# Last inverse-transform pieces placed among the first unit's products, single-pass bank preparation, one half of each stage result evacuated by VectorE

**Profiler page.** One profiled execution on the slowest core, in us unless ns is written; L12 is line 12 of the kernel. 1 busy time (PEld: TensorE's weight loads), 2 busy tenths in 40 slices (PEclk: granted clock), 3 DMA queues, 4 the chain that ended last, 5 costly groups with the idle time before them and its releaser, 6 DMA issues.

```text
span 1122.5 us, 13359 instructions
## 1 busy us (share of the span) xinstructions
PE 1109.4 (99%) x4842; PEld 890.1 (79%) x4842; DVE 733.0 (65%) x900; ACT 761.5 (68%) x1125; POOL 291.3 (26%) x228
## 2 busy tenths in 40 slices
PE   8999899999999999999999999999999999999998
PEld 4666678888888888888888888888888888888886
DVE  6777367566566667566677776666666666665665
ACT  0221588888888888888899766666665666665654
POOL 4876411102102102111269731111111120120000
PEclk9999999999999999999999999999999999999999
DMA  9887300100200200200311200200200101000000
GB/s 256 279 256 226 114 1 1 67 8 1 74 1 1 74 1 1 74 1 1 112 38 57 93 1 1 74 1 1 74 1 24 51 1 37 38 1 1 37 1 37
DMA packets 31185, 59.30 MB, mean 53 GB/s; under 512 B 3600, under 2 KB 19856, under 8 KB 31120
## 3 DMA queue, kind: packets, MB, share of 16 engines
q1 hardware_dynamic: 24784, 48.10, 13.2%
q10 hardware_dynamic: 6336, 10.36, 2.7%
HBM read 39.94 MB, written 18.51 MB: 52 GB/s over the span
## 4 chain that ended last, share of the span: by engine, by line
PE 88%; ACT 6%; DVE 4%; issue 2%; DMA 1%; POOL 0%; ACTq 0%
PE ps L384 41%; PE ps L373 12%; PE ps L375 12%; PE ps L374 12%; PE ps L337 3%; PE ps L312 2%; PE ps L328 2%; PE ps L329 2%; PE ps L320 2%; ACT e L491 2%; DVE e L611 2%; ACT e L493 1%; ACT ystage L485 1%; DMA f_ring<-f_dev 1%; ACT w_hi L467 1%
## 5 line engine op out<-in xcount | busy, mean ns | idle before, releaser
L616 DVE TENSOR_TENSOR g_lo<-e,g_hi 128x502 fp32r<-128x502 f32 (+1 forms) x288 | 277.1, 990 | 135.7 <-ACT g_hi L523 135.7
L373 PE MATMUL ps<-op_hi,w_hi 128*128 128x502 f32 x672 | 262.5, 391 | 2.8 <-ACT ps L518 1.7
L375 PE MATMUL ps<-op_lo,w_hi 128*128 128x502 f32 x672 | 261.8, 390 | 0.0
L374 PE MATMUL ps<-op_hi,w_lo 128*128 128x502 f32 x672 | 261.2, 389 | 0.0
L384 PE MATMUL ps<-g_lo,w_hi 128*128 128x502 f32 x768 | 237.4, 390 | 1.7 <-DVE g_lo L616 1.5
L384 PE MATMUL ps<-g_hi,w_hi 128*128 128x502 f32 x768 | 236.2, 389 | 0.0
L384 PE MATMUL ps<-g_hi,w_lo 128*128 128x502 f32 x768 | 235.6, 388 | 0.0
L682 POOL TENSOR_TENSOR op_lo<-op_raw,op_hi 128x1004 fp32r<-128x1004 f32 (+1 forms) x48 | 100.3, 2091 | 487.9 <-ACT op_hi L475 487.9
L384 PEld LDWEIGHTS ps<-g_lo,w_hi 128*128 128x128 f32 x768 | 143.6, 188 | 33.0 <-DVE g_lo L616 4.4
L384 PEld LDWEIGHTS ps<-g_hi,w_lo 128*128 128x128 f32 x768 | 144.5, 188 | 29.3
L384 PEld LDWEIGHTS ps<-g_hi,w_hi 128*128 128x128 f32 x768 | 144.1, 188 | 29.5 <-ACT g_hi L523 0.6
(11 more groups left out here) (51 smaller groups left out, 1149.8 us busy)
## 6 DMA issues: line engine op xcount, KB each, us to landing
f_ring<-f_dev SPq DMA_DIRECT2D x32, 384.0 KB, 4.4
op_raw<-y SPq DMA_DIRECT2D x36, 251.0 KB, 3.6
x_ring<-x_dev SPq DMA_DIRECT2D x32, 192.0 KB, 4.7
y<-ystage SPq DMA_DIRECT2D x12, 502.0 KB, 2.8
out_dev<-ystage SPq DMA_DIRECT2D x12, 502.0 KB, 2.8
y<-ystage ACTq DMA_DIRECT2D x24, 235.0 KB, 2.8
w_raw<-w_dev ACTq DMA_DIRECT2D x16, 256.0 KB, 4.3
w_raw<-w_dev SPq DMA_DIRECT2D x16, 256.0 KB, 3.1
```

The lines of the kernel that those rows point to most:

```text
L373: pe.matmul(out, w_hi[p][:, cols], hi, start=start, stop=False, skip_group_check=True)
L374: pe.matmul(out, w_lo[p][:, cols], hi, start=False, stop=False, skip_group_check=True)
L375: pe.matmul(out, w_hi[p][:, cols], lo, start=False, stop=True, skip_group_check=True).then_inc(done, 1)
L616: return dve.tensor_tensor(g_lo[:, tiles, :], e[:, tiles, :], f32(g_hi[:, tiles, :]), ALU.subtract)
```

**Starting point.**

- time, median of 3 runs: 1123.72 us (1123.43 to 1124.48)
- the profiled execution: its own time, its span: 1124.28 us, 1122.5 us
- granted TensorE clock over the span: 1.0 of full speed
- TensorE busy: 1109.4 us (99%)
- ScalarE busy, VectorE busy, GpSimd busy: 761.5 us (68%), 733.0 us (65%), 291.3 us (26%)
- chain that ended last: PE 88%, ACT 6%, DVE 4%, issue 2%, DMA 1%
- last transform group's matmuls end; first product of the first unit starts: 119.78 us; 129.43 us
- steady part: start of one unit's product to the start of the same product a unit later: 10.22 us (167.07 to 177.29 us), for 45 matmuls
- one product (three matmuls) in the steady part, start to start: 0.68 us (169.10 to 169.78 us)

**Computes.**

```python
X = np.fft.rfft(x, axis=1)
F = (filt_r + 1j * filt_i)[None, :, :]
x = np.fft.irfft(X * F, n=3008, axis=1).reshape(6016, 256)
h = x @ moe_w_in
x = np.where(h > 0.0, h, np.exp(np.minimum(h, 0.0)) - 1.0) @ moe_w_out
h = x @ moe2_w_in
out = (h * np.clip(h + 3.0, 0.0, 6.0) / 6.0) @ moe2_w_out
```

**Change tried.** Three things change together. First, the seven last pieces (`LAST_I` onwards) are issued one behind each of the first unit's seven products, and ScalarE evacuates them between that unit's own operations; the operands of stage 0 are loaded and split into their parts one group of the transform earlier (`FIRST_OP`). Second, the two preparing matmuls on banks 5 and 6 read the float32r tiles `w_hi` and `op_hi` in place of the float32 tile `mats`, and stand inside the unit loop, after waits for the operands, the first weights and the transpose of group 30. Third, the first half (t = 0) of each stage's output is evacuated by VectorE, between its low-part subtraction and its second activation step, and the second half alone by ScalarE.

```diff
...
 NPIECE = len(ORDER) * PIECES
+LAST_I = NPIECE - PIECES
 XSLOTS = 8
...
 NOP = len(OP_PIECES)
+FIRST_OP = NG - NOP - 1
 
...
 
+        def wait_stage_stored(eng, s, t):
+
+            if s == 0:
+                for slot in (2 * t, 2 * t + 1):
+                    eng.wait_ge(y0_stored[slot], 16 * pieces_in(slot, NPIECE))
+            else:
+                eng.wait_ge(y_stored[t], 16 * s)
+
         def w_step(p):
...
             sp.dma_start(y0[:, :, TOK:].rearrange("o p t -> p o t"), pad_zero[:]).then_inc(pad_stored, 16)
-            for i in range(NG + PIECES):
+            for i in range(NG):
                 if FSLOTS <= i + FSLOTS - 1 < NG:
...
                     load_x(i + XSLOTS - 1)
-                if i == 26:
+                if i == FIRST_OP - 2:
                     load_xr(0)
...
                     part_i(n)
-            for n in range(NPIECE - PIECES, NPIECE):
-                part_i(n)
-            for b in (BANK_B, BANK_C):
-                pe.matmul(bank(b), mats[:, 0:P], mats[:, 0:T], start=True, stop=True)
 
...
                 s, p = u // PAIRS, u % PAIRS
+                if u == 0:
+                    pe.wait_ge(op_hi_done, NOP)
+                    pe.wait_ge(op_lo_done, NOP)
+                    pe.wait_ge(w_hi_done, 1)
+                    pe.wait_ge(w_lo_done, 1)
+                    pe.wait_ge(back_ready, NG - 1)
+                    for b in (BANK_B, BANK_C):
+                        pe.matmul(bank(b), w_hi[0][:, 0:P], op_hi[0][:, 0, :], start=True, stop=True)
                 if u < NU:
...
                     up(u, bank(BANK_A), A11, B11, True, p1_done)
+                    if u == 0:
+                        part_i(LAST_I)
                     if u:
...
                     up(u, bank(BANK_X), S3, T3, True, p7_done)
+                    if u == 0:
+                        part_i(LAST_I + 1)
                 if v == 0:
...
                     up(u, bank(BANK_A), S2, T2, False, p6_done)
+                    if u == 0:
+                        part_i(LAST_I + 2)
                     up(u, bank(BANK_B), A12, B21, False, p2_done)
+                    if u == 0:
+                        part_i(LAST_I + 3)
                 if v >= 0:
...
                     up(u, bank(BANK_C), S1, T1, False, p5_done)
+                    if u == 0:
+                        part_i(LAST_I + 4)
                     up(u, bank(BANK_A), A22, T4, False, p4_done)
+                    if u == 0:
+                        part_i(LAST_I + 5)
                 if v >= 0:
...
                     up(u, bank(BANK_C), S4, B22, False, p3_done)
+                    if u == 0:
+                        part_i(LAST_I + 6)
                 if v >= 0:
...
 
-            def evacuate(s, t):
-                if s == 0:
-                    for slot in (2 * t, 2 * t + 1):
-                        act.wait_ge(y0_stored[slot], 16 * pieces_in(slot, NPIECE))
+            def evacuate(s):
+                wait_stage_stored(act, s, 1)
+                act.wait_ge(d12_done, PAIRS * (s + 1))
+                dst = ystage[:, 1].rearrange("p (o t) -> p o t", o=2)
+                if s < NS:
+                    act.copy(dst, out_pair(1)).then_inc(out_evac[1], 1)
                 else:
-                    act.wait_ge(y_stored[t], 16 * s)
-                dst = ystage[:, t].rearrange("p (o t) -> p o t", o=2)
-                if s < NS:
-                    act.copy(dst, out_pair(t)).then_inc(out_evac[t], 1)
-                else:
-                    act.activation(dst, out_pair(t), ACT.Copy, scale=1.0 / 6.0).then_inc(out_evac[t], 1)
+                    act.activation(dst, out_pair(1), ACT.Copy, scale=1.0 / 6.0).then_inc(out_evac[1], 1)
 
...
 
-            for i in range(NG + PIECES):
-                n = piece_at(i - 1) if i <= NG else None
+            for i in range(NG + 1):
+                n = piece_at(i - 1)
                 if n is not None:
...
                         weight_hi(p)
-                if NG <= i:
-                    evac_piece(NPIECE - PIECES + i - NG)
-                if NG - NOP <= i < NG:
-                    operand_hi(0, i - NG + NOP)
+                if FIRST_OP <= i < FIRST_OP + NOP:
+                    operand_hi(0, i - FIRST_OP)
 
...
                     act.copy(bank(BANK_B), bank(BANK_A)).then_inc(copy1_done, 1)
+                    if u == 0:
+                        evac_piece(LAST_I)
                 if v >= 0:
...
                     act.copy(h2[:, 0, :], bank(BANK_X)).then_inc(s7_done, 1)
+                    if u == 0:
+                        evac_piece(LAST_I + 1)
                 if v >= 0:
...
                     act.copy(bank(BANK_C), bank(BANK_A)).then_inc(copy2_done, 1)
+                    if u == 0:
+                        evac_piece(LAST_I + 2)
                     act.wait_ge(p2_done, u + 1)
...
                     first_act(u, e[:, TILE11, :], bank(BANK_B), neg11, e11_ready)
+                if u == 0:
+                    evac_piece(LAST_I + 3)
+                    evac_piece(LAST_I + 4)
                 if u < NU and s + 1 < 2 * NS and PREP_AT <= p < PREP_AT + NOP:
...
                     act.copy(g_hi[:, TILE11, :], e[:, TILE11, :]).then_inc(hi11, 1)
+                    if u == 0:
+                        evac_piece(LAST_I + 5)
                 k = u - 2 - (NS - 1) * PAIRS
...
                     first_act(u, e[:, TILE21:TILE22 + 1, :], h2[:], negpair, epair_ready)
-                if p == 0 and u:
-                    act.wait_ge(d21_done, u)
-                    evacuate(s - 1, 0)
                 if u < NU:
...
                     first_act(u, e[:, TILE12, :], bank(BANK_C), neg12, e12_ready)
+                if u == 0:
+                    evac_piece(LAST_I + 6)
                 if p == 0 and u:
-                    act.wait_ge(d12_done, u)
-                    evacuate(s - 1, 1)
+                    evacuate(s - 1)
 
...
 
+            def evacuate(s):
+                wait_stage_stored(dve, s, 0)
+                dve.wait_ge(d21_done, PAIRS * (s + 1))
+                dst = ystage[:, 0].rearrange("p (o t) -> p o t", o=2)
+                if s < NS:
+                    dve.tensor_copy(dst, out_pair(0)).then_inc(out_evac[0], 1)
+                else:
+                    dve.tensor_scalar(dst, out_pair(0), 1.0 / 6.0, None, ALU.mult).then_inc(out_evac[0], 1)
+
             def low(tiles):
...
                 if u == NU:
+                    evacuate(2 * NS - 1)
                     break
...
                 low(TILE11).then_inc(lo11, 1)
+                if u and u % PAIRS == 0:
+                    evacuate(u // PAIRS - 1)
                 second_act(u, h2[:], e[:, TILE21:TILE22 + 1, :], epair_ready, mpair_done)
...
                         weight_lo(p)
-                if i == NG - NOP - 1:
+                if i == FIRST_OP - 1:
                     operand_sums(0)
-                if i >= NG - NOP:
-                    operand_lo(0, i - NG + NOP)
+                if FIRST_OP <= i < FIRST_OP + NOP:
+                    operand_lo(0, i - FIRST_OP)
```

**Estimate beforehand.** The prediction took TensorE, busy 99% of the span, to bound the kernel. About 3.6 us at the start and 1.0 us at stage boundaries sum to 4.6 us, giving 1119.1 us, range 1116.8 to 1121.6.

**Effect.** About level: a run takes 0.4% less time than it did.

The changed kernel takes 1119.47 us (median of 6, 1118.67 to 1121.03) against 1123.70 us (median of 6, 1123.13 to 1125.23): a ratio of 0.996, interval 0.995 to 0.997, so 4.2 us less. The profiled executions have spans of 1122.5 and 1117.9 us, 4.5 us apart before rounding.

The account below looks back on a forecast made before the run.

Parts of the forecast that it names:

- a faster kernel as the likeliest case: Whole kernel: faster by over 0.2% at chance 0.77, within 0.2% at 0.14, slower by over 0.2% at 0.09.
- the start: From the end of the transform's last group to the second unit: net gain of about 3.6 us.
- the stage boundaries: ScalarE loses one of two 0.98 us copies; five short TensorE waits for its L518 copy, 1.0 us together, should mostly go.
- a gain of at most 5.6 us: Start: 2.4 us from transpose wait and preparation, plus filled waits in the first two units, bounded at about 5.6 us.
- a new wait of 2.3 us: Second unit's first output product: TensorE waits about 2.3 us for the last evacuation, which stands behind ScalarE's last activation.
- The preparation in single passes: Preparing matmuls before the first unit: single passes take about 0.45 us for 1.71, a gain of 1.26 us.
- The pieces among the products: First unit: pieces stay TensorE work, change place and fill its waits, about 1.6 us, perhaps also 0.7 and 0.87 us in the second.
- the wait for the last transpose: Before the first unit: this 1.1 us TensorE wait goes, because preparation and first product need no last transpose.
- The feared delay through VectorE: Rival at 11 boundaries: VectorE's evacuation delays the second activation step by 0.8 us each; 1129 us; slower by over 0.2%: 0.09.

**Why the prediction was right, and which of its terms were off.**

The forecast of about 1119.1 us, 1116.8 to 1121.6 us, with a faster kernel as the likeliest case, held: 1119.47 us were measured. Its sum was 3.6 us at the start and 1.0 us at the stage boundaries. The traces show 3.9 us at the start, 2.4 us at the boundaries, and 1.0 us lost at the end, for which the sum had no term. Two misses of 1.4 and 1.0 us cancelled, so that the time came out within 0.4 us of the forecast is in part luck. The sum for the start does not come out of its own terms either: a gain of at most 5.6 us less a new wait of 2.3 us is 3.3 us, not 3.6.

**The main cause is the new order at the start of the first unit.** With ScalarE evacuating both halves as before, and only the pieces, the preparation and the earlier loading of the first operands changed, the kernel took 1119.92 us against 1123.47 us (ratio 0.9967, interval 0.9953 to 0.9981), most of the 4.2 us of the full change. From the last transform group's last matmul to the second unit's fifth product TensorE took 21.06 us in the changed kernel where it had taken 24.97 us. The earlier loading of the first operands belongs to this order and was not taken back by itself; the two kernels without it ended the transform at 118.2 and 118.9 us, inside the scatter of the six with it.

**The preparation in single passes: right, a little less than counted.** The forecast counted 1.26 us for preparing the two banks with single-pass matmuls. Put back on the float32 tile, the two matmuls delayed the second matmul of the first product by 1.23 us and the second unit's fifth product by 0.92 us (whole time 1120.68 us); with the pieces put back ahead of the unit, what was left of the new start was worth 1.10 us. The Trainium skill's page "FP8 and Floating Point Precision", section "TensorE Precision Notes", says that a true float32 matmul takes four passes through the array; the trace agrees, with 1.71 us for the two float32 matmuls and about 0.46 us for the two of a single pass, at 0.23 us from start to start.

**The pieces among the products: right, and so was nearly its price.** Putting them back ahead of the first unit lengthened the stretch by 2.8 us, and the kernel took 1121.65 us. Of these 2.8 us, 1.1 us is the wait for the last transpose, now hidden under preparation and first product. The rest is a trade: the old waits in the first two units are filled, and a new one of 1.97 us stands before the second unit's first output product, where the forecast counted 2.3 us. It is ScalarE's queue: from 133.00 us, when the activations of the first unit's pair start, it runs without a gap of note to the last piece's evacuation at 136.16 us and its first copy of the second unit. With that evacuation moved ahead of the activations, the wait only moved to the product behind that copy (2.21 us), which started 18.14 us behind the transform's last pass in place of 18.01. So the place of this evacuation did not matter; that it is the sum of ScalarE's work which sets the time follows from its unbroken queue, and no run took work out of it.

**The stage boundaries: the mechanism right, the size off by more than two.** The forecast said that a ScalarE with one copy of 0.98 us fewer would release its copy for the next unit in time. It does, at all five boundaries. But it sized the gain by the table of waits, 1.0 us in total, and it was 2.4 us: five times 0.47 us by the starts. A product that had to wait 0.20 us by the table started 0.36 us late, and its second matmul followed after 0.33 us in place of 0.22. The table reads idle time behind a modelled end of 0.39 us for a matmul, while matmuls without a wait follow each other in 0.23 us; that difference of 0.16 us has to be added for every wait, and here 0.11 us more for the second matmul. With VectorE's evacuation as the only change the loss at the boundaries was gone just the same. The Trainium skill's "TensorEngine Tiling (Array Packing)", section "PSUM Bottleneck", advises to use ScalarE and VectorE both for evacuating PSUM; the trace agrees in the first layer and shows no gain in the second, where the units behind a boundary took 10.22 us before as well.

**The feared delay through VectorE: absent.** The forecast's strongest rival was a second activation step delayed by 0.8 us at each of 11 boundaries. VectorE's copies took 1.20 us, and in the timeline of the first boundary its next step still had to wait 0.21 us for its activation, so the copy did not hold it up; no unit behind a boundary took more than 10.23 us, and units 56 to 95 took 397.84 us in both kernels.

**The end: a missing term.** The forecast had no term for the end of the kernel. From the last matmuls to the end of the span the changed kernel takes 5.98 us for 4.94. With ScalarE back on the very last first half it was 5.10 us. About 0.25 us is VectorE's later and slower copy, 1.20 us for 1.01; about 0.75 us, read from the traces and not isolated by a run, is a trail of last packets at a sixteenth of the full rate, as if one of the 16 DMA engines finished its share late, in the profiles that have a transfer of instructions among the last stores. So of the 2.4 us that VectorE's evacuation gains at the boundaries, 1.3 us stay; as the only change it measured 1123.20 us against 1123.47 us, which isn't told apart from nothing (ratio 0.9994, interval 0.9984 to 1.0003).

**What stays open.** The stretches of the touched code give 5.2 us, the medians 4.2 us (interval 3.4 to 5.6 us). The transform, which is common to both, ended from 117.3 to 119.7 us in eight profiles, and this scatter is larger than the difference. Another 0.84 us come and go with a late subtraction of VectorE early in the second layer, in four of eight profiles. Part of the difference may also be the clock: three of the six timed executions of the changed kernel had a mean granted clock of 0.997 or 0.998 and a median of 1120.41 us, the three with 0.999 one of 1118.79 us. In the kernel with the moved evacuation a trace shows a spell of the lower clock right behind the 2.21 us wait, worth 1.7 us; that the same happens in some executions of the changed kernel behind its 1.97 us wait fits the numbers, but no trace of it was taken.

**What to carry to other kernels.**

Work that must be done before a stage, but whose result the stage needs late, is worth most as a filler between the first products of the stage, where the pipeline of the other engines is still empty; count what it costs the engine that evacuates it, as the new wait was there (1.97 us) and moving one step within that engine's queue only moved it. Size waits of TensorE by the distances between the starts of matmuls against a unit without a wait, not by the table of idle times: here the table showed 1.0 us of 2.4. And read the last stores too, since a term of 1 us at the end weighs as much as five boundaries of 0.2 us.

**What the runs showed of the hardware.**

- The granted clock fell to its lower level (1.2 GHz) at the end of a single TensorE wait of 2.21 us in the middle of full load, for about 3.4 us, with matmuls of 502 columns starting 0.42 us apart in place of 0.23: 1.7 us lost, nearly as much as the wait itself. The changed kernel's profiled execution and those of three of its variants passed a wait of 1.97 or 1.98 us at the same place with the clock at 1.00. The Trainium skill's "TensorE: Matmul & The Clock Gate", section "What's actually happening", names the same two levels, 2.4 and 1.2 GHz, of which the lower follows idleness; the trace agrees with 1.00 and 0.50 by window.
- One transfer of 8 KB of instructions among the last stores went with a trail of 0.74 us at a sixteenth of the rate, in five kernels of five; in the three kernels where it lay before or behind those stores there was no such trail.
